# Attention, routed experts and a dense layer in one kernel: routing scratch data in PSUM, and four smaller moves

## What was changed

1. `left` (the logits still open) and `T` (the round's values) live in PSUM from round 1 on, with `full`, `sel`, `GQf`, `slot` and `lane`; the compares of a count read T through an expert-major view with a stride of 8. A round has one step less before its first count.
2. All three gathers of turn 1 are issued after the low part of tile C, f = KF2 - 6; before, one each after f = KF2 - 7, KF2 - 6 and KF2 - 5. The later turns keep their places. The counts of round 1 come at steps of 15 passes (16 before), those of round 2 start at -60 (-50 before), those of later rounds at -86 (-88).
3. The digit search compares and tallies its 24 columns in two portions of 8 and 16.
4. In the last turn the products of the last three hidden tiles are held back and made output tile by output tile; SyncE, not GpSimd, waits for the last stores.
5. The constants are no longer made in a block of their own ahead of the attention; the scales from beta are computed for tiles 0 to 3 first, the others in two later portions.

```diff
+            nc.gpsimd.memset(identf[:, :], 0.0).then_inc(blank_ok, 1)
+            nc.gpsimd.memset(up_f[:, :], 1.0).then_inc(blank_ok, 1)
+            pool.wait_ge(blank_ok, 2)
+            nc.gpsimd.affine_select(out=identf[:, :], in_=identf[:, :], compare_op=ALU.not_equal, fill=1.0, base=0,
+                                    pattern=[[-1, C]], channel_multiplier=1).then_inc(ident_ok, 1)
+            nc.gpsimd.affine_select(out=up_f[:, :], in_=up_f[:, :], compare_op=ALU.is_gt, fill=0.0, base=0,
+                                    pattern=[[1, C]], channel_multiplier=-1).then_inc(ident_ok, 1)
...
+            def beta_step(lo, hi, i):
+                root_, rec, all_ = sqb_all[:, lo:hi, :], rec_b[:, lo:hi, :], beta_all[:, lo:hi, :]
+                if i == 0:
+                    stepped(nc.vector.tensor_scalar_max(root_, root_, 1e-20))
+                elif i == 1:
+                    stepped(nc.vector.reciprocal(rec, root_))
+                elif i == 2:
+                    stepped(nc.vector.tensor_tensor(rec, all_, rec, ALU.mult))
+                elif i == 3:
+                    stepped(nc.vector.tensor_tensor(rec, rec, root_, ALU.add))
+                else:
+                    stepped(nc.vector.tensor_scalar(root_, rec, 0.5, None, ALU.mult))
+
+            def beta(lo, hi):
+                for i in range(5):
+                    beta_step(lo, hi, i)
+
+            def beta_rest(n, i):
+                if n == (1 if i < 3 else 2):
+                    beta_step(8, NT, i)
+
+            dve.wait_ge(ident_ok, 2)
...
-            stepped(nc.vector.tensor_scalar_max(sqb_all[:, :, :], sqb_all[:, :, :], 1e-20))
-            stepped(nc.vector.reciprocal(rec_b[:, :, :], sqb_all[:, :, :]))
-            stepped(nc.vector.tensor_tensor(rec_b[:, :, :], beta_all[:, :, :], rec_b[:, :, :], ALU.mult))
-            stepped(nc.vector.tensor_tensor(rec_b[:, :, :], rec_b[:, :, :], sqb_all[:, :, :], ALU.add))
-            stepped(nc.vector.tensor_scalar(sqb_all[:, :, :], rec_b[:, :, :], 0.5, None, ALU.mult))
+            beta(0, 4)
...
+            beta(4, 8)
             for n in range(NT):
                 nxt = n + 1 < NT
                 invert_late(n, 2)
+                beta_rest(n, 3)
                 take_p8(n)
                 residual(n, 0)
                 invert_late(n, 3)
+                beta_rest(n, 4)
...
+OVER = (0, 8, NT)
+HELD = 3
...
-        V = PS[:, 3, 128:128 + E * NT].rearrange("p (e m) -> p e m", e=E)
+        left = PS[:, 3, 0:NT * E].rearrange("p (m e) -> p m e", e=E)
+        T = PS[:, 3, NT * E:2 * NT * E].rearrange("p (m e) -> p m e", e=E)
...
+        free = 2 * NT * E
+        base3 = PS[:, 3, free:free + 3].bitcast(I32)
+        full = PS[:, 3, free + 8:free + 8 + E]
+        sel = PS[:, 3, free + 16:free + 16 + NT]
+        GQf = PS[:, 3, free + 48:free + 48 + 2 * NT].rearrange("p (a m) -> p a m", a=2)
...
+        own = NT * E
+        slot = PS[:, 3, own:own + NT]
+        lane = PS[:, 3, own + NT:own + 2 * NT]
...
-                    j = f - (KF2 - 7)
-                    if k < E - 1 and 0 <= j < MT_TOK:
-                        gather(k + 1, j)
+                    if k == 0 and f == KF2 - 6:
+                        for j in range(MT_TOK):
+                            gather(1, j)
+                    if 0 < k < E - 1 and 0 <= f - (KF2 - 7) < MT_TOK:
+                        gather(k + 1, f - (KF2 - 7))
...
-                flat = V[:, :, :].rearrange("p e m -> p (e m)")
                 t = (cand if cands == 3 else cur).bitcast(F32)[:, 0:cands]
-                chain(v.tensor_tensor(above[:, 0:cands, :, :].rearrange("p c e m -> p c (e m)"),
-                                      flat.unsqueeze(1).to_broadcast([C, cands, E * NT]),
-                                      t.unsqueeze(2).to_broadcast([C, cands, E * NT]), ALU.is_ge))
+                chain(v.tensor_tensor(above[:, 0:cands, :, :],
+                                      T.rearrange("p m e -> p e m").unsqueeze(1).to_broadcast([C, cands, E, NT]),
+                                      t.unsqueeze(2).unsqueeze(3).to_broadcast([C, cands, E, NT]), ALU.is_ge))
...
+                    for lo, hi in zip(OVER, OVER[1:]):
+                        v.tensor_tensor(over[:, lo:hi, c0:CANDS], best[:, lo:hi].unsqueeze(2).to_broadcast([C, hi - lo, nc_]),
+                                        cand16.bitcast(F32)[:, c0:CANDS].unsqueeze(1).to_broadcast([C, hi - lo, nc_]),
+                                        ALU.is_ge).then_inc(over_ok, 1)
...
-                        chain(v.tensor_scalar(delta[:, :], digit[:, :], -1.0, None, ALU.add))
-                        chain(v.tensor_scalar(full[:, :], PS[:, 4, 0:E], digit[:, 0:1], None, ALU.is_equal))
-                        chain(v.tensor_tensor(cur[:, :], cand16[:, 0:1], delta[:, :], ALU.bitwise_xor))
+                        chain(v.scalar_tensor_tensor(full, PS[:, 4, 0:E], digit[:, 0:1], pref[:, NT - 1, :], ALU.is_equal, ALU.mult))
...
+                W, t = (logits[:, :, :], tmp[:, :, :]) if r == 0 else (left, T)
+                chain(v.tensor_reduce(best[:, :], W, AX.X, ALU.max))
+                chain(v.tensor_tensor(t, W, ebc(best[:, :]), ALU.is_equal))
+                chain(v.tensor_tensor(t, t, pref[:, :, :], ALU.mult))
+                chain(v.tensor_reduce(top[:, :], t, AX.X, ALU.max))
                 if r == 0:
+                    chain(v.tensor_tensor(onehot[:, :, :], t, ebc(top[:, :]), ALU.is_equal))
                     search_digits()
                 else:
-                    chain(v.tensor_scalar(tmp[:, :, :], onehot[:, :, :], -0.5, 2e38, ALU.add, ALU.mult))
-                    chain(v.tensor_tensor(V[:, :, :].rearrange("p e m -> p m e"), tmp[:, :, :], ebc(best[:, :]), ALU.min))
+                    chain(v.tensor_tensor(T, T, ebc(top[:, :]), ALU.subtract))
+                    chain(v.scalar_tensor_tensor(T, T, BIG, ebc(best[:, :]), ALU.mult, ALU.add))
                     search_pairs(r, SPLIT_FROM[min(r, 2)])
                 thr = cur[:, 0:1].bitcast(F32)
...
+                chain(v.tensor_scalar(sel, slot, 0.0, None, ALU.is_ge))
+                chain(v.tensor_tensor(tmp[:, :, :], ebc(sel), pbc, ALU.max))
+                chain(v.scalar_tensor_tensor(left.rearrange("p m e -> p (m e)"), tmp[:, :, :].rearrange("p m e -> p (m e)"),
+                                             -BIG, W.rearrange("p m e -> p (m e)"), ALU.mult, ALU.add))
...
+                    if m in OVER:
+                        pe.wait_ge(over_ok, (len(OVER) - 1) * i + OVER.index(m) + 1)
...
-            def count_at(first, split_at):
-                return [first + 16 * i + 10 * min(max(i - split_at, 0), PARTS) for i in range(COUNTS)]
+            def count_at(first, step, split, split_at):
+                return [first + step * i + split * min(max(i - split_at, 0), PARTS) for i in range(COUNTS)]
 
             def with_places(at):
                 return at + [at[-1] + 21] + [at[-1] + 45 + 6 * h for h in range(NT // HOT)]
 
-            FIRST = {1: -12, 2: -50, 3: -88}
+            COUNT_AT = {1: count_at(-11, 15, 9, SPLIT_FROM[1]), 2: count_at(-60, 16, 10, SPLIT_FROM[2]), 3: count_at(-86, 16, 10, SPLIT_FROM[2])}
...
-                    if h >= 0:
+                    if 0 <= h < (KF2 if k < E - 1 else KF2 - HELD):
                         if h == 0:
                             pe.wait_ge(whole_ok, SPLIT["B", k, KD - 1])
                         pe.wait_ge(hi_ok, SPLIT["C", k, h])
@@ -1460,6 +1507,12 @@
                         pe.wait_ge(rest_ok, SPLIT["C", k, h])
                         for j in range(MT_TOK):
                             fourth(k, j, h, 1)
+                for j in range(MT_TOK if k == E - 1 else 0):
+                    for part in range(2):
+                        for h in range(KF2 - HELD, KF2):
+                            if j == 0:
+                                pe.wait_ge(rest_ok if part else hi_ok, SPLIT["C", k, h])
+                            fourth(k, j, h, part)
...
-def constants(nc, identf, up_f):
-
-    with nc.semaphore("filled_ok") as filled_ok, nc.semaphore("shaped_ok") as shaped_ok, nc.Block() as block:
-        @block.gpsimd
-        def _(pool):
-            nc.gpsimd.memset(identf[:, :], 0.0).then_inc(filled_ok, 1)
-            nc.gpsimd.memset(up_f[:, :], 1.0).then_inc(filled_ok, 1)
-            pool.wait_ge(filled_ok, 2)
-            nc.gpsimd.affine_select(out=identf[:, :], in_=identf[:, :], compare_op=ALU.not_equal, fill=1.0, base=0,
-                                    pattern=[[-1, C]], channel_multiplier=1).then_inc(shaped_ok, 1)
-            nc.gpsimd.affine_select(out=up_f[:, :], in_=up_f[:, :], compare_op=ALU.is_gt, fill=0.0, base=0,
-                                    pattern=[[1, C]], channel_multiplier=-1).then_inc(shaped_ok, 1)
-            pool.wait_ge(shaped_ok, 2)
```

(68 more changed lines are left out.)

## The computation

```python
def _moe_ref(x, w_gate, w1, w2):
    N, D = x.shape                       # 3072, 384
    E = w_gate.shape[1]                  # 8
    cap = N // E                         # 384
    logits = x @ w_gate
    flat = logits.flatten()
    order = np.argsort(-flat)
    assigned = -np.ones(N, dtype=np.int64)
    counts = np.zeros(E, dtype=np.int64)
    for idx in order:                    # greedy, the largest logit first
        tok, e = (int(idx) // E, int(idx) % E)
        if assigned[tok] >= 0 or counts[e] >= cap:
            continue
        assigned[tok] = e
        counts[e] += 1
...
    for e in range(E):
        mask = assigned == e
        h = np.maximum(x[mask] @ w1[e], 0.0)
        out[mask] = h @ w2[e]

def _moe2_ref(x, w_in, w_out):           # d_ff = 2048
    h = x @ w_in
    g = h * (1.0 / (1.0 + np.exp(-h)))
    return g @ w_out

# x is the output of a delta-rule attention over q, k, v, beta (4 x 8 heads, 768 steps of 48),
# whose keys are normalised and whose updates are scaled by beta
```

## Where the time went without the edit

| what | value |
|---|---|
| time, median of 3 runs (lowest to highest) | 1046.62 us (1043.93 to 1047.89) |
| the profiled execution: its time, its span | 1046.98 us, 1045.3 us |
| busy: TensorE, VectorE, GpSimd, ScalarE | 942.7 (90%), 677.4 (65%), 529.0 (51%), 417.1 (40%) us |
| mean granted TensorE clock, as a share of full speed | 0.96 |
| share of the chain that ended last: the passes (PE PS L1350) | 58% |
| TensorE busy in the 480 us from 520 to 1000 us | 479.45 us |
| TensorE busy in 435 to 520 us | 77.41 us |
| TensorE's waits from 425 to 560 us | 6.4 us, once, for `cs` (VectorE); 1.2 us, once, for `act_t` (GpSimd) |
| compares of a count (L1160), sums (L1164), mean of one | 758 ns, 730 ns |
| `tmp<-onehot` (L1241, from SBUF to SBUF), mean of one from 520 to 920 us; in round 1, with GpSimd idle | 813 ns; 0.26 us |
| first routing, from its first reduce to the first pass of turn 0 | 346.84 to 385.97 us |

### Its profile

How to read it: one execution, slowest core, us unless ns; L and a number is a source line. 1 busy time by engine, 2 the same in 40 slices (tenths; PEclk the granted TensorE clock), 3 DMA queues, 4 the chain that set the end, 5 groups by cost and what they waited for, 6 DMA issues and landing times.

```text
span 1045.3 us, 32445 instructions
## 1 busy us (share of the span) xinstructions
PE 942.7 (90%) x13967; PEld 881.8 (84%) x13967; DVE 677.4 (65%) x1546; ACT 417.1 (40%) x962; POOL 529.0 (51%) x651
## 2 busy tenths in 40 slices
PE   4888899888988449979999999999999999999996
PEld 3777788777877339969999999999999999999996
DVE  6767677766654487787787767767768768742000
ACT  3444444444433033334335335335335335326321
POOL 3235555555550035347458458449449448449532
PEclk9999999999998559989999999999999999999998
DMA  8422222111110040040040030040030040030000
GB/s 297 132 65 66 64 65 64 50 50 50 50 42 19 9 144 1 2 142 24 1 145 23 11 134 23 1 144 24 1 136 24 9 136 23 9 129 24 16 1 23
DMA packets 31567, 61.97 MB, mean 59 GB/s; under 512 B 3776, under 2 KB 23360, under 8 KB 31040
## 3 DMA queue, kind: packets, MB, share of 16 engines
q1 hardware_dynamic: 28352, 50.45, 15.1%
q0 software_dynamic: 3072, 9.44, 2.8%
HBM read 50.44 MB, written 9.44 MB: 57 GB/s over the span
## 4 chain that ended last, share of the span: by engine, by line
PE 61%; DVE 3%; POOL 1%; issue 0%; DMA 0%; ACT 0%; DVEq 0%
PE PS L1350 58%; DVE PS L1242 1%; PE PS L1368 1%; PE PS L1329 1%; DVE over L1202 0%; PE PS L1321 0%; POOL xgT L1024 0%; PE PS L1306 0%; DVE hot L1272 0%; POOL w_lo L1028 0%; DMA xg<-x_rows,idx 0%; POOL out L1041 0%; POOL act_t L1024 0%; DVE tmp L1235 0%; DVE onehot L1237 0%
## 5 line engine op out<-in xcount | busy, mean ns | idle before, releaser
L1024 POOL TENSOR_TENSOR act_t<-whole,act_t 128x384 fp32r<-128x384 f32 x192 | 203.7, 1063 | 248.5 <-ACT whole L1095 247.5
L1089 ACT ACTIVATE act_t<-PS 128x384 fp32r<-128x384 f32 x192 | 94.5, 492 | 362.0 <-PE PS L1350 359.7
L1350 PE MATMUL PS<-w_out_hi,act_t 128*128 128x384 f32 x768 | 221.7, 344 | 1.2 <-POOL act_t L1024 1.2
L1350 PE MATMUL PS<-x2T,w_in_hi 128*128 128x384 f32 x768 | 221.0, 344 | 0.0
L1350 PEld LDWEIGHTS PS<-x2T,w_in_hi 128*128 128x128 f32 x768 | 141.7, 189 | 0.8 <-ACT x2T L1087 0.6
L1350 PEld LDWEIGHTS PS<-w_out_hi,act_t 128*128 128x128 f32 x768 | 140.9, 189 | 1.5 <-POOL act_t L1024 1.5
L1350 PE MATMUL PS<-w_out_lo,act_t 128*128 128x384 f32 x384 | 132.4, 345 | 0.0
L1350 PE MATMUL PS<-x2T,w_in_lo 128*128 128x384 f32 x384 | 131.1, 341 | 0.0
L1350 PE MATMUL PS<-xgT,w_hi 128*128 128x384 f32 x384 | 110.2, 347 | 1.1 <-ACT whole L1093 0.6
L1350 PE MATMUL PS<-act_t,w_hi 128*128 128x384 f32 x384 | 106.0, 336 | 0.0
L1095 ACT ACTIVATE whole<-PS 128x384 f32<-128x384 f32 x192 | 93.4, 487 | 0.0
(11 more groups left out here) (211 smaller groups left out, 1837.4 us busy)
## 6 DMA issues: line engine op xcount, KB each, us to landing
w_sb<-moe_w SPq DMA_DIRECT2D x16, 1536.0 KB, 8.2
k_in<-k_t SPq DMA_DIRECT2D x24, 192.0 KB, 3.1
KQ<-q_t SPq DMA_DIRECT2D x48, 96.0 KB, 2.4
v_in<-v_t SPq DMA_DIRECT2D x24, 192.0 KB, 2.7
x_rows<-ysb SPq DMA_DIRECT2D x48, 96.0 KB, 2.2
w_in<-moe_w_in SPq DMA_DIRECT2D x1, 3072.0 KB, 10.9
w_out<-moe_w_out SPq DMA_DIRECT2D x1, 3072.0 KB, 20.0
xg<-x_rows,idx POOLq DMA_INDIRECT x24, 3.1
```

The source lines that it names most:

```text
L1024: nc.gpsimd.tensor_tensor(lo, whole_of(t), hi.bitcast(F32), ALU.subtract).then_inc(rest_ok, 1)
L1089: nc.scalar.activation(hi, src, func).then_inc(hi_ok, 1)
L1350: ins = mm(o, a, b, start=start, stop=stop, skip_group_check=True)
```

## Timing with the edit

New time over old: 0.9855, so faster.

The changed kernel takes 1032.88 us (median of 4 runs, 1028.88 to 1034.64); the kernel before took 1047.26 us beside it (median of 4, 1043.93 to 1048.04). The ratio is 0.9855, with a 95% interval of 0.9811 to 0.9899. The profiled execution took 1034.64 us, its span 1032.9 us.

A forecast was written before the change was run, and what follows sets the result against it. TensorE was taken to set the time in the turns, so only its waits could yield gain, with round 0 wholly on the path. Gains of 8 + 2 + 2 + 1.5, rounded down by 1, gave 12.5 us: 1034 us, between 1027 and 1041.

The forecast's parts named there:

- round 0: Wholly on the path: tallying eight columns under the second compare saves 1.6 us in eight digits, the shorter tail 0.4: 2 us.
- the tail: Behind the last pass: two each of the copies and scatters go under passes, 1.5 us, after a wait for the last low part.
- the start: Ahead of the attention: separate block gone, reciprocal cut to a sixth, 2.5 us, less 0.5 for extra VectorE steps in tiles.
- the small waits: Added waits, for which the sum of the gains was rounded down by 1 us.
- the largest term: End of turn 0: values in PSUM end TensorE's 6.41 us wait; with the 1.2 us wait and half-clock restart, 8 of 9.3 back.
- The rival that was priced at 1040 us: Hold-up moves to the next operation between SBUF operands, 1040 us; called likelier than slow strided reads, no chance of its own.
- the way to a slower kernel: Strided reads slow the counts' compares by half; TensorE waits 0.2 us at some 90 counts: 1052 us, held unlikely; slower 0.05.

## Review

### Why the prediction was right, and which of its steps were not

The forecast was 1034 us (1027 to 1041); 1032.88 us was measured. The forecast gain was 12.5 us, the measured difference of the medians 14.4 us. The terms, by the traces, are 9.0 us from the turns, 1.5 us from round 0, 4.0 us from the tail and nothing to be seen from the start: 14.5 us. That the sum came so close is in part luck: the tail and the small waits came out 3.5 us better than their terms, the start 2 us worse, and the largest term came in by other parts of the change than the one it was mainly put down to.

**The main cause.** The gain is for the most part a wait that is gone: at the end of turn 0 TensorE stood 6.4 us for the first count of round 2 and 1.2 us for a low part, and then ran a while at a granted clock of 0.50. Behind the longer wait was VectorE, held up beside GpSimd: the write of the round's values, an operation with two inputs in SBUF that otherwise took 0.37 us, took 6.58 us, and ended with GpSimd's unbroken run of SBUF operations. The changed kernel has no such wait, and its turns take 640.3 us instead of 649.3 us.

The Trainium skill says in "SBUF — State Buffer", section "SBUF: two separate sides", that VectorE and GpSimd share a port pair under an exclusive lock: whichever starts first, a GpSimd operation that reads SBUF or a VectorE operation with two SBUF inputs, has it for its whole instruction, and the other is blocked. The traces agree about which operations are caught: the same xor took 0.17 us with one of its inputs in PSUM, and up to 6.45 us with both in SBUF. In length the long hold-ups go further than one instruction: the one of 6.45 us outlasted six GpSimd instructions of about 1 us each that began after it was due. Such long ones are rare. In the changed kernel none of the 105 xors of the loop took more than 1.14 us, which is no more than one GpSimd instruction and its own time.

**What removed it: the step that was wrong.** The prediction expected the values in PSUM to take away the wait for the count, and gave the gathers in one go and the faster round 1 only the 1.2 us wait for a low part. The placement does free the one operation. (The values were written to PSUM before too; what the change moved there is the input that they are made from.) With one input in SBUF instead of two that write took 0.37 us even where the long wait came back. But TensorE is not freed by it. With the gathers of turn 1 apart again the turns took 648.6 us, with the older places of the counts 649.6 us, both with the placement kept: in both the first xor behind the first count was held instead. And with the bookkeeping put back in SBUF and the rest kept, the turns took 644.0 us, so 5.3 of the 9.0 us are there without the placement; the kernel took 1034.0 us, ratio 0.985 as with the whole change (0.9855), in times that can't resolve the other 3.7 us. No run has the placement alone.

What counts most is the order in time. Round 1 ends earlier (the first gather starts 64.1 us behind the first pass of turn 0, and not 68.1 us). One low part more is made ahead of GpSimd's wait for the indices. And no low part lies between the gathers any more, where in the kernel before two of round 2's steps took 1.79 and 1.74 us instead of 0.36. So round 2's first steps run ahead of GpSimd's run, and GpSimd is less far behind. The 1.2 us wait for a low part was gone with the gathers apart too, and 0.5 us of it was back with the older places: the faster round 1 removes it by itself.

**The rival that was priced at 1040 us** (the hold-up moves to the next operation between SBUF operands) is real, but did not come about in this arrangement. It did in five others: the first xor was held 6.45, 6.37 or 2.89 us, with its operand in PSUM the second one 4.62 us, and with both xors freed, at the older places, VectorE's low part of w2 5.82 us. With both xors at a single input in SBUF the turns were short, 641.0 us, even with the gathers apart; with the older places they still took 646.6 us. So the gain can be had back by time, or by operands where no further such operation stands on the way; moving only the operation that happened to be caught moves the hold-up.

**The start: 2 us forecast, none seen.** The forecast took a block ahead of the attention and most of a reciprocal away. TensorE does begin 2.1 us earlier (8.78 against 10.89 us); the reciprocal fell from 1.35 to 0.35 us, a quarter and not the sixth of the forecast. The lead is lost in the third tile. Its four transposes begin at 23.88 us (25.79 us with the old start put back), but in all eight traces with the new start TensorE stood 1.3 to 1.6 us in the middle of them, and in neither of the two with the old start; they end at 26.72 us (26.45 us with the old start). The first output tile comes at 44.3 us (44.1 in the kernel before). With the old start put back alone the kernel took 1034.4 us, ratio 0.9859; these times don't rule out 2 us, the traces show where the lead goes. The step that failed is that a lead at the first pass is carried through the attention, which at that time shares the DMA with 6 MB of weights (DMA share 1.0 up to 30 us). The rows put the stop down to no engine and no transfer ("issue"), so its cause is open:

```profile
23.88 0.69 PE L659 MATMUL PS<-identf,K 128*128 128x128 f32 x2
...
26.14 0.58 PE L659 MATMUL PS<-identf,K 128*128 128x128 f32 x2 [1.58 <-issue]
```

**The tail: 1.5 us forecast, 4.0 measured.** The term counted two of three copies and scatters, 2.2 us by the traces. It passed over the engine that waits for the stores: with that wait put back on GpSimd alone, the stretch behind the last pass took 7.75 us instead of 5.98. The forecast wait for the last low part was there, 0.50 us, and is contained in the turns.

**Round 0: 2 us forecast, 1.5 measured.** A digit saved 0.13 us (2.29 to 2.16) and not 0.2, since the tally that overlaps the second compare takes 0.89 us instead of 0.77.

**Waits from tighter places: 1 us forecast, none seen.** The compares stayed at 758 ns, so the way to a slower kernel, strided reads that take half as long again, was not taken.

### What to carry to other kernels

When one engine's small operation takes 6 us in one place and 0.2 us elsewhere, look at what GpSimd does meanwhile, and at the operation's inputs: two in SBUF, beside a GpSimd that is behind and never pauses, can be enough. Give every such operation on the critical loop one input in PSUM or a scalar operand, or keep GpSimd from falling behind; curing only the one that was caught moves the hold-up to the next, as it did twice here. Judge parts of a change by the stage they act in: an attention stage that wanders by 5.8 us hides gains of 2 us, while the turns repeat within 0.6 us.

### What was not expected of the hardware

- A VectorE xor of three numbers was held 6.45 us through six whole GpSimd instructions. In the changed kernel the same xor was done after 0.79 us, at 459.08 us, although GpSimd went on without a visible pause. That is the usual case there: 16 xors of that trace, from the first pass on, were due while GpSimd passed straight from one instruction to the next, and all 16 were done within 0.1 us of the first such change. Just before the first pass, in round 1, that xor was passed over at one such change and took 1.66 us. What decides isn't shown by the rows and stays open; all hold-ups of over 2.4 us fell at the end of turn 0, where GpSimd was behind.
- The cost is spread everywhere: the xor of each loop step took 399 ns on average in the changed kernel, and 220 ns, as a three-operand form with one input in SBUF, in the kernels that avoid the pair. Part of it moves on: VectorE's low parts of w2 went from 1276 ns to 1517 and 1620 ns there.
- Two inputs in SBUF are not the only form that is lengthened: in the kernel before `tmp<-onehot`, with one, took 0.26 us in some rounds and 0.95 us in others. None of that kind was seen to last longer than about one GpSimd instruction.
- Reading PSUM with a stride of 8 elements cost a compare of 576 elements nothing (758 ns both ways).
- The engine that waits for the last stores is worth 1.8 us: 7.75 us behind the last pass with GpSimd, 5.98 us with SyncE.
